# Fused attention and two gated layers: the inverse of the softmax row sums formed on GpSimd in place of VectorE

**Profile.** The page is one execution under the profiler, slowest core; times in us unless marked ns, Lnnn a source line. Parts: engine busy times, 40 slices in busy tenths (PEclk is TensorE's granted clock), DMA queues, the critical chain, the costliest instruction groups (busy, mean ns, idle before and its releaser), DMA issues.

```text
span 1264.9 us, 23852 instructions
## 1 busy us (share of the span) xinstructions
PE 1230.1 (97%) x9008; PEld 1129.3 (89%) x9008; DVE 535.7 (42%) x1160; ACT 457.1 (36%) x889; POOL 278.5 (22%) x257
## 2 busy tenths in 40 slices
PE   5899999999999999999999999999999999999998
PEld 4666666665799999999999999999999999999997
DVE  6889889887362222222222326242222212122221
ACT  5787787787532121212121224322121202111120
POOL 4666667665350000000000015330000000000000
PEclk9999999999999999999999999999999999999999
DMA  5455554452421010100101034311011010101011
GB/s 126 99 124 129 124 132 120 108 125 76 116 98 39 2 37 0 37 10 27 37 0 37 0 88 117 122 51 39 4 35 37 0 37 0 37 0 37 0 20 19
DMA packets 114775, 71.05 MB, mean 56 GB/s; under 512 B 62640, under 2 KB 99504, under 8 KB 114736
## 3 DMA queue, kind: packets, MB, share of 16 engines
q1 hardware_dynamic: 114576, 70.21, 21.8%
q10 hardware_dynamic: 160, 0.30, 0.1%
HBM read 47.48 MB, written 14.16 MB: 49 GB/s over the span
## 4 chain that ended last, share of the span: by engine, by line
PE 88%; DVE 5%; issue 3%; ACT 2%; POOL 1%; DMA 0%; SPq 0%; ACTq 0%; DVEq 0%; POOLq 0%
PE psum L616 16%; PE psum L618 16%; PE psum L617 16%; PE psum L631 8%; PE psum L633 8%; PE psum L632 8%; PE psum L524 5%; PE psum L495 5%; PE psum L545 4%; DVE row_sum_eps L882 2%; DVE probs L873 2%; ACT probs_t L716 1%; PE psum L550 1%; ACT probs L708 0%; PE psum L574 0%
## 5 line engine op out<-in xcount | busy, mean ns | idle before, releaser
L616 PE MATMUL psum<-xs_hi,w_hi_a 128*128 128x288 f32 x1024 | 303.1, 296 | 0.0
L617 PE MATMUL psum<-xs_lo,w_hi_a 128*128 128x288 f32 x1024 | 302.1, 295 | 0.0
L618 PE MATMUL psum<-xs_hi,w_lo_a 128*128 128x288 f32 x1024 | 301.2, 294 | 0.0
L957 DVE TENSOR_TENSOR h_raw<-silu,psum 128x288 f32<-128x288 f32 x192 | 87.2, 454 | 483.4 <-PE psum L618 463.2
L787 ACT ACTIVATE silu<-psum 128x288 f32<-128x288 f32 x192 | 79.1, 412 | 541.4 <-PE psum L618 541.3
L631 PE MATMUL psum<-h_hi,wo_hi 128*128 128x288 f32 x768 | 227.1, 296 | 0.0
L633 PE MATMUL psum<-h_hi,wo_lo 128*128 128x288 f32 x768 | 226.5, 295 | 0.0
L632 PE MATMUL psum<-h_lo,wo_hi 128*128 128x288 f32 x768 | 226.2, 294 | 0.0
L618 PEld LDWEIGHTS psum<-xs_hi,w_lo_a 128*128 128x128 f32 x1024 | 192.8, 188 | 0.0
L616 PEld LDWEIGHTS psum<-xs_hi,w_hi_a 128*128 128x128 f32 x1024 | 191.9, 187 | 0.4 <-issue 0.4
L617 PEld LDWEIGHTS psum<-xs_lo,w_hi_a 128*128 128x128 f32 x1024 | 192.2, 188 | 0.0
(11 more groups left out here) (68 smaller groups left out, 1572.4 us busy)
## 6 DMA issues: line engine op xcount, KB each, us to landing
k_raw<-kT SPq DMA_DIRECT2D x30, 288.0 KB, 4.5
q_stack<-q_split SPq DMA_DIRECT2D x60, 144.0 KB, 2.5
w_raw<-wg SPq DMA_DIRECT2D x24, 256.0 KB, 4.2
w_raw<-wv SPq DMA_DIRECT2D x24, 256.0 KB, 4.6
w_raw<-wo SPq DMA_DIRECT2D x24, 256.0 KB, 2.8
x_raw<-x SPq DMA_DIRECT2D x8, 576.0 KB, 4.4
y<-sq_y SPq DMA_DIRECT2D x8, 576.0 KB, 3.3
x_raw<-y SPq DMA_DIRECT2D x8, 576.0 KB, 4.2
```

Source lines behind the costliest of these rows:

```text
L616: pe.matmul(dst, w_hi, xs_hi[:, k, :], start=(k == 0), stop=False)
L617: pe.matmul(dst, w_hi, xs_lo[:, k, :], start=False, stop=False)
L618: mm = pe.matmul(dst, w_lo, xs_hi[:, k, :], start=False, stop=(k == KT - 1))
L957: dve.tensor_tensor(h_raw[:, f % 2, :], silu[:, f % 2, :], psum[:, V_BANK + f % 2, 0:CH], ALU.mult).then_inc(s_h, 1)
```

**Timings so far.**

| | before |
|---|---|
| median of 3 runs | 1266.07 us (1265.38 to 1266.3) |
| span of the profiled execution | 1264.9 us |
| TensorE matmul busy | 1230.1 us (97%) |
| VectorE busy | 535.7 us (42%) |
| ScalarE busy | 457.1 us (36%) |
| GpSimd busy | 278.5 us (22%) |
| share of the chain that ended last | PE 88%, DVE 5%, issue 3%, ACT 2%, POOL 1% |
| granted TensorE clock | 9 or more tenths in all 40 slices |

**Reference program.**

```python
def _attn_ref(q, k, v, tau):
    scale = 1.0 / np.sqrt(q.shape[-1])
    scores = scale * np.matmul(q, k.transpose(0, 1, 3, 2))
    thresh = np.max(scores, axis=-1, keepdims=True) - tau
    scores = np.where(scores >= thresh, scores, -1000000000.0)
    scores = scores - np.max(scores, axis=-1, keepdims=True)
    attn = np.exp(scores)
    attn = attn / (np.sum(attn, axis=-1, keepdims=True) + 1e-09)
    return np.matmul(attn, v).astype(np.float32)

# x: (4 * 576, 512) from the heads; rms = sqrt(mean(x * x) + 1e-6), first layer only
# layer(x) = (silu(x @ w_gate) * (x @ w_val)) @ w_out, d_ff = 1536; twice
```

**Patch.** The two small operations on the row sums (add the epsilon, take the inverse) leave VectorE's order of work. GpSimd does them directly ahead of its scaling of each batch: an add followed by a power of -1, whose exponent is read from a new column of constants set at the start. GpSimd waits for the masks of the batch itself, and then for its own two results.

```diff
+        minus_one = sb("minus_one", [P, 1], F32)
...
+        s_minus_one = sem("s_minus_one")
...
-            def inverse(s, par, batch):
-
-                a, b = (0, TL + 1) if batch == 0 else (TL + 1, TILES)
-                cols = slice(par * TILES + a, par * TILES + b)
-                dve.wait_ge(s_mask, TILES * s + b + SLOTS)
-                dve.tensor_scalar(row_sum_eps[:, cols], row_sum[:, cols], EPS_SUM, None,
-                                  ALU.add).then_inc(s_sum_eps, 1)
-                dve.wait_ge(s_sum_eps, 2 * s + batch + 1)
-                dve.reciprocal(row_inv[:, cols], row_sum_eps[:, cols]).then_inc(s_inv, 1)
-
             def step(s, par, half, at):
                 for t in range(TILES):
                     if has(at, 0):
@@
                     if t == 0:
                         if has(at, 1):
                             mask(s - 1, 1 - par, TILES - 1)
-                            inverse(s - 1, 1 - par, 1)
                     elif has(at, 0):
                         mask(s, par, t - 1)
-                        if t - 1 == TL:
-                            inverse(s, par, 0)
@@ gpsimd
+            pool.memset(minus_one[:, :], -1.0).then_inc(s_minus_one, 1)
...
+            pool.wait_ge(s_minus_one, 1)
...
+            def inverse(s, par, batch):
+
+                a, b = (0, TL + 1) if batch == 0 else (TL + 1, TILES)
+                cols = slice(par * TILES + a, par * TILES + b)
+                pool.wait_ge(s_mask, TILES * s + b + SLOTS)
+                hold(pool)
+                pool.tensor_scalar(row_sum_eps[:, cols], row_sum[:, cols], EPS_SUM, 1.0,
+                                   ALU.add, ALU.mult).then_inc(s_sum_eps, 1)
+                pool.wait_ge(s_sum_eps, 2 * s + batch + 1)
+                hold(pool)
+                pool.tensor_tensor(row_inv[:, cols], row_sum_eps[:, cols],
+                                   minus_one[:, 0:1].to_broadcast([P, b - a]), ALU.pow).then_inc(s_inv, 1)
+
             def normalise(s, par, batch):
 
+                inverse(s, par, batch)
                 pool.wait_ge(s_inv, 2 * s + batch + 1)
```

**After the run.** New time over old: 0.9971, so close to no change.

The changed kernel took 1262.46 us (median of 7 runs, 1261.7 to 1262.93) against 1266.07 us beside it: ratio 0.9971, 95% interval 0.9962 to 0.998. That is 3.6 us faster, where 9 us were forecast. The profiled execution after spans 1260.6 us, against 1264.9 us before.

What follows compares the result with a forecast made beforehand. TensorE, nearly always busy in the attention, was taken as the bound, stalling once per pair on a late mask. Regaining 16 x 0.6 = 10 us, with GpSimd's longer path costing nothing, gave 1257 us, range 1250 to 1264 us.

Steps and rivals of the forecast that it cites:

- the change acts in the attention alone: Whole kernel: only the attention was to change, where TensorE is nearly always busy and stalls once per pair on a late mask.
- it should hold: GpSimd, batch 0: scaling begins about 1 us later, leaving about 1 us of 2.7 us slack before the transposes.
- the 1.87 us of the epsilon add: VectorE, five-column add: seems held until GpSimd's 2.65 us k_stack subtraction is done; the ends lie within 0.03 us.
- The gain per pair, 0.5 to 0.7 us: TensorE in the attention: time regained per pair once the add and reciprocal leave VectorE.
- The sum of 10 us for 16 pairs: TensorE in the attention: 16 x 0.6 = 10 us, the 7.8 us of mask waits plus the reload behind each.
- VectorE had caught up: Attention: most of the about 2 us per pair removed was not on TensorE's path, VectorE catching up within a few tiles.
- The slack: GpSimd scaling before the transposes: four tiles scaled by 215.9 us, transposes from 218.58 us, 2.7 us shrinking to about 1 us.
- The way to a slower kernel that was named: GpSimd: add and power take some 3 us, TensorE waits about 1.2 us per pair, 1275 us; chance of slower 0.09.

**Why the prediction was right in the attention and wrong in the sum.**

**What decided the outcome: the new column moved the other tensors.** Two steps of the prediction failed. It said that the change acts in the attention alone, and so had no term for the column that the change allocates in the midst of the tensors; that cost 4.0 us. And it took GpSimd's longer path to cost nothing ("it should hold"); that cost 3.4 us.

The first is the larger. With that column alone added to the kernel before, the time was 1269.69 us against 1265.74 us, 3.95 us slower; with the whole change but the column allocated last it was 1258.20 us. So the moved work is worth 7.5 us, the placement takes 4.0 us of it, and 3.6 us were measured. Of the 4.0 us, 3.3 us are in the 16 gate-and-value phases (38.50 us each in place of 38.29 us). Most of the rest fits the end of the program: in the profiles 7.1 us in place of 6.2 us pass from the last matmul to the end of the span, with stores to `out` that land in 3.4 us in place of 2.9 us. Why a matmul or a store is slower at another place stays open.

**Why VectorE stalled was read rightly.** The prediction put the 1.87 us of the epsilon add down to GpSimd's subtraction for `k_stack`, since both ended within 0.03 us. The other adds of the trace before bear it out; three of them:

```profile
28.23 0.20 DVE L882 TENSOR_SCALAR row_sum_eps<-row_sum 128x4 f32<-128x4 f32 x1
48.00 0.44 DVE L882 TENSOR_SCALAR row_sum_eps<-row_sum 128x4 f32<-128x4 f32 x1
218.56 0.17 DVE L882 TENSOR_SCALAR row_sum_eps<-row_sum 128x4 f32<-128x4 f32 x1
```

Of the 32 adds, 22 started beside a GpSimd subtraction and ended 0.01 to 0.04 us after it, whatever was left of it: the second of these ran beside one that ended at 48.42 us. The nine with nothing on GpSimd beside them took 0.17 us, as the third. The first ran beside GpSimd's scaling, another kind of instruction (TENSOR_SCALAR in place of TENSOR_TENSOR), and took 0.20 us. With the add left out, and the reciprocal kept at its place, the reciprocal took 0.19 us inside the same subtraction and the kernel took 1254.80 us. The add is thus held to the end of GpSimd's subtraction, while the reciprocal and the one-column threshold (0.17 to 0.21 us throughout) are not. The Trainium skill has a rule that fits, in Advanced Engine Details and Errata, VectorE Performance Modes: the second SBUF port of VectorE is shared with GpSimd, and a two-port VectorE instruction and GpSimd's block each other. The add has source and destination in SBUF and five or four columns on both sides, which meets the conditions of place and shape that the section gives for such a mode. That the add is held while GpSimd subtracts agrees with this case's trace. The other direction does not show in it, for the subtraction took 2.65 us with the add beside it and 2.66 us in the changed kernel, where VectorE has no such add. That this mode was in use is not visible, and shape alone does not set the add apart, since the reciprocal has the same.

**The gain per pair, 0.5 to 0.7 us, was nearly right.** The pair period (from the long tile of scores of one pair to that of the next) fell from 18.93 to 18.19 us, 0.74 us, and TensorE's 7.8 us of waits on masks from 30 us on went to none. The sum of 10 us for 16 pairs is close to the 10.9 us that the kernel before gained when only its add was left out. VectorE had caught up more than half of the 1.87 us stall; the prediction said most of it. The stall of the four-column add, 1.08 us in every other pair, cost TensorE nothing: the period was 18.93 us with it and without it.

**That GpSimd's longer path "should hold" was right in the steady part and wrong at the start.** The slack was read from one pair in the middle. There the path to the first scaling grew from 0.46 to 1.85 us, 1.4 us where 1 us was forecast, and no transpose waited: four tiles were scaled at about 212.0 us (209.13 + 4 x 0.73) and their transposes started at 212.60 us, 0.6 us of slack where 1 us was forecast. But the first pairs have no such slack: the first transposes already waited 0.83 us for the scaling before, and waited 2.71 us after, and the second pair's waited another 1.29 us. The end of the attention, where no scores stand between the transposes, lost some 0.5 us more (32.9 us from the last pair's long tile to the layers, against 32.4 us with the add left out). The price in all is the difference of two measured kernels with no tensor moved: 1258.20 - 1254.80 = 3.4 us.

**The balance.** The add with its stall was worth 10.9 us, GpSimd's longer path took back 3.4 us, the column's place 4.0 us: 10.9 - 3.4 - 4.0 = 3.5 us, against 3.6 us measured. Only the last term is a test, since 10.9 - 3.4 is by its making the 7.5 us of the kernel with the column last. The measured time lies inside the stated 1250 to 1264 us, near its upper end, but neither cost was in the sum behind that range, so that is partly luck. Had the column moved nothing, the gain would have been 7.5 us where 9 us were forecast, and part of this closeness is luck too: the stall gave 0.9 us more than the sum of 10 us and GpSimd's path cost 3.4 us instead of nothing.

**The way to a slower kernel that was named, add and power at 3 us together, did not come about.** They took 1.4 us, with 0.4 us of passing on between and behind them.

**What to carry to other kernels.**

An operation on a few columns whose time varies from 0.17 to 1.87 us is a stall, and its end tells whose: look for the other engine's instruction that ends at the same time. Slack read from the steady part does not hold at the ramp, so look at the first two rounds too, where the pipeline waits for the very engine that gets the work. When a change allocates so much as one column, put it behind everything else, or measure the column by itself, before a difference of 0.3% is credited to the moved work. The place of tensors is also a thing to try by itself: an unread block of 64 bytes per partition made this kernel 2.5 us faster, against 3.6 us for the whole change. Not tested is the add kept on VectorE at a point where GpSimd does not subtract; the nine such adds of the trace before took 0.17 us each.

**What the runs showed of the hardware that was not expected.**

The same matmuls, at the same granted clock (1.00 from 320 to 1200 us in every profile, the 2.4 GHz level), run at three speeds by where tensors lie: a gate phase of 288 matmuls took 38.29 us as the kernel stood, 38.50 us with 4 bytes per partition allocated ahead of the inputs, and 38.08 us with 64 bytes. All of it falls to the 192 matmuls whose weights stayed where they were while their inputs moved: over the 16 chunks they took 25.60, 25.79 and 25.39 us on average, which is 133.3, 134.3 and 132.3 ns from one start to the next. The 96 matmuls of weights that moved along with the inputs took 12.70, 12.70 and 12.69 us, 132.2 to 132.3 ns each. So the kernel as it stood already lost 1 ns on each of the 192, and with 64 bytes they run at the pace of the others. The program's time went from 1265.74 us to 1269.69 and to 1263.27 us with this and the slower stores to `out` (3.4 us in place of 2.9 us with either). The rule behind it stays open.

On GpSimd a power over 128x5 elements took 1.18 us, over 128x4 about 1.02 us, and over 96x3 0.85 us: by an estimate from these, some 0.16 us for each column on top of a fixed 0.4 us (1.18 - 5 x 0.16).
